# Windowed attention in cells of 256 queries and two heads, with q and k laid out by columns at launch, high and low halves on 128 rows, and bias and maximum on VectorE

## The chip, the cores and the metric

One core of a Trainium2 chip. The metric is the device time of one execution in microseconds (us); lower is better. The profiler's record of one execution (the trace) is read through a page and through questions put to it. PE is TensorE, DVE is VectorE, ACT is ScalarE, POOL is GpSimd, SP is SyncE; PEld are TensorE's weight loads.

## The reference, cut to what matters

```python
def _attn_ref(q, k, v, n_global, n_local):          # q, k, v: (2, 8, 768, 64); n_global 8, n_local 96
    scores = scale * np.matmul(q, k.transpose(0, 1, 3, 2))
    rel = pos[:, None] - pos[None, :]
    is_global = pos[None, :] < int(n_global)
    is_local = (rel >= 0) & (rel < int(n_local))
    keep = is_global | is_local
    dist = np.where(is_global & ~is_local, float(n_local), np.abs(rel).astype(np.float32))
    scores = scores - slopes[:, None, None] * dist
    scores = np.where(keep, scores, -1e9)
    a = np.exp(scores - np.max(scores, axis=-1, keepdims=True))
    return np.matmul(a / (np.sum(a, axis=-1, keepdims=True) + 1e-09), v)
```

Its output, 1536 tokens of 512, then goes through a gated MLP (a mix of each token with the one before it, products with w_k, w_v and w_r) and through a normalized MLP (w_ch1, w_ch2). All of it is float32; the kernel gets float32 accuracy from fp32r products by splitting each operand in a high half (the value rounded to fp32r) and a low half (the rest) and adding three products: high with high, high with low, low with high.

## The kernel before

**Attention** works on pairs, one batch entry and two heads each: 8 pairs, each in six tiles of 128 queries, 48 tiles n in all. `load_qk` and `load_v` on SyncE bring a pair in token order, in pieces of 256 bytes. TensorE turns q and k (`pe_qk_transposes`); ScalarE and VectorE split them into halves (`act_split`, `dve_split`); GpSimd copies the columns of keys that a tile sees from its neighbours (`pool_far`, L447). A tile sees 232 keys: 8 global ones, 96 before the tile and its own 128; the first tile of a pair sees 128. `pe_scores` (L539 to L542) makes the scores of both heads in one group of four products of 464 columns: the bias by a bf16 identity, then the three products of halves, each with a contraction over the two heads' 128 rows in which the other head's rows of k are zero. `dve_maximum` (L919) takes the negated maximum, `act_exp` (L744) the exponentials of each head, `pe_prob_transposes` turns them, `act_pT` and `dve_pT` evict the turned tiles, `pe_weighted` (L575, L576) multiplies by v, with a column of ones that gives the sum. A plain f32 product of `pe_weighted` appears in the trace as two instructions. `dve_norm` divides, `pe_x_transposes` turns the result into xT, which holds the tokens by columns.

**Order.** Every engine runs a loop over i, one tile per step, written out by hand: scores of tile i, transposes of tile i - 2, value products of tile i - 3. The split of pair p + 1 is spread over the tiles of pair p. The pairs come whole, so block 0 of the tokens (the first 256 of both entries) is complete only when the last pair has begun.

**The matmul stage** follows: 78 units of weights (`load_unit`, split by `act_weights` L758 and `pool_weights` L453) in three blocks of 512 tokens. Its first unit, k0, needs the mix of block 0 (`act_mix`, `dve_mix`, `act_mix_hi`, `dve_mix_lo` L953); the mix of its first four slices is placed at i = 41, 42 and 53.

Of the kernel before, what the change touches and what calls it, by code (L numbers as in the profile page):

```python
# [14 lines left out]
P = 128  # L15
# [3 lines left out]
def windowed_attention_mlp(nc, q, k, v, n_global, n_local, mu_k, mu_r, w_k, w_v, w_r, g_ln, w_ch1, w_ch2, out):  # L19
# [16 lines left out]
    TILES = PAIRS * NT  # L36
    GROUPS = TILES // 3
    assert (B, H, D, C, FK, FC, NT) == (2, 8, 64, 4, 8, 16, 6) and TB == 512

    with ExitStack() as ctx:  # L40
# [12 lines left out]
        ident_b = sb("ident_b", [P, P], BF16)  # L53
        mean_r = sb("mean_r", [P, P], F32R)
        muk, mur, omk, omr, gln = (sb(n, [P, C]) for n in ("muk", "mur", "omk", "omr", "gln"))
        eps, zero = sb("eps", [P, 1]), sb("zero", [P, 1])
# [12 lines left out]
        q_raw = [ab(f"q_raw{i}", [P, NT, 2, D]) for i in range(2)]  # L69
        k_raw = [ab(f"k_raw{i}", [P, NT, 2, D]) for i in range(2)]  # L70
        v_cur = [ab(f"v_cur{i}", [P, NT, 2, D + 1]) for i in range(2)]
        v_far = [ab(f"v_far{i}", [G + L, NT, 2, D + 1]) for i in range(2)]
        q_hi, q_lo = ([ab(f"{n}{i}", [P, S], F32R) for i in range(2)] for n in ("q_hi", "q_lo"))
        k_hi, k_lo = ([ab(f"{n}{i}", [P, 2, NT, WG], F32R) for i in range(2)] for n in ("k_hi", "k_lo"))
        probs = [ab(f"probs{i}", [P, 2, WG]) for i in range(3)]
        pT = [ab(f"pT{i}", [P, 2, 2, P]) for i in range(2)]
        ntop = ab("ntop", [P, 2, 2])
        x_tok = [ab(f"x_tok{i}", [P, 3, 2, D]) for i in range(2)]
        den = ab("den", [P, 6])
        rel = ab("rel", [P, W])  # L80
        dist = ab("dist", [P, WG])
        dist0 = ab("dist0", [P, P])
# [4 lines left out]
        bias = ab("bias", [P, H, WG], BF16)  # L87
        bias0 = ab("bias0", [P, H, P], BF16)
# [32 lines left out]
        def flat(a):  # L121
# [3 lines left out]
        pool_const, const, tab, pool_tab = (sem(n) for n in ("pool_const", "const", "tab", "pool_tab"))  # L125
        d_const, d_counts = sem("d_const"), sem("d_counts")
        d_qk = [[sem(f"d_qk{part}{slot}") for slot in range(2)] for part in range(4)]
        d_v = [sem(f"d_v{slot}") for slot in range(2)]
        q_hi_done, k_hi_done, k_own, k0_hi, k0_lo, k_far = (sem(n) for n in ("q_hi_done", "k_hi_done", "k_own", "k0_hi", "k0_lo", "k_far"))
        t_full, t_free = sem("t_full"), sem("t_free")  # L130
        s_full, top, probs_done, pT_full, pT_act, pT_dve, pv_done, den_done, norm = (
            sem(n) for n in ("s_full", "top", "probs_done", "pT_full", "pT_act", "pT_dve", "pv_done", "den_done", "norm"))
# [15 lines left out]
        POOL_IDENT, POOL_REL, POOL_COL, POOL_ZERO, POOL_ONES, POOL_FIRST_ZEROS, POOL_ALL = 2, 3, 4, 5, 9, 13, 17  # L148
        C_COPIES, C_ZEROS, C_DIST0, C_ALL = 9, 13, 24, 29
        TAB_HEADS, TAB_ALL, POOL_TAB_ALL = 4, 6, 12  # L150
# [3 lines left out]
        LAG_T, LAG_V, LAG_X = 2, 3, 7  # L154
        PARTS = {1: 0, 2: 2, 4: 1, 5: 3}
        T_USE = {("qk", 0, part): n for n, part in enumerate((0, 2, 1, 3))}
        Q_SPLIT, K_SPLIT = {(0, 0): 1, (0, 1): 2}, {(0, 2): 1, (0, 3): 2}
        for i in range(TILES + LAG_X):
            pair, t = divmod(i, NT)
            if i < TILES and t in PARTS and pair + 1 < PAIRS:  # L160
                T_USE[("qk", pair + 1, PARTS[t])] = len(T_USE)
                splits = Q_SPLIT if PARTS[t] < 2 else K_SPLIT
                splits[(pair + 1, PARTS[t])] = len(splits) + 1
            if i >= LAG_X and (i - LAG_X) % 3 == 2:
                T_USE[("x", (i - LAG_X) // 3)] = len(T_USE)
        T_USES = len(T_USE)

        def t_bank(use):
            return bank[:, T_BANK[use % 2], :]

        def qk_part(pair, part):
            return (q_raw if part < 2 else k_raw)[pair % 2], 3 * (part % 2)

        def score_view(n):
            w = WG if n % NT else P
            return bank[:, S_BANK[n % 2], 0:2 * w].rearrange("p (u w) -> p u w", u=2)
# [4 lines left out]
        def on_dve(n):  # L181
            return n % 3 == 2 and n < TILES - 1

        PT_ACT = [sum(not on_dve(m) for m in range(n + 1)) for n in range(TILES)]
        PT_DVE = [sum(on_dve(m) for m in range(n + 1)) for n in range(TILES)]

        def own_keys(x, pair, u, t0):
            return x[pair % 2][u * D:(u + 1) * D, u, t0:t0 + 3, G + L:WG]

        def far_copies(x, pair, part):  # L190
            tile = x[pair % 2]
            own = tile[:, :, :, G + L:WG].bitcast(F32)
            to, fr = (slice(1, 4), slice(0, 3)) if part == 2 else (slice(4, NT), slice(3, NT - 1))
            copies = [(tile[:, :, to, G:G + L], own[:, :, fr, P - L:P])]
            if part == 2:
                copies.append((tile[:, :, 1:NT, 0:G], own[:, :, 0:1, 0:G].broadcast_to([P, 2, NT - 1, G])))
            return copies

        def far_count(pair, part):
            return 6 * (pair - 1) + (4 if part == 2 else 6)  # L200

        def zeros_like(x):
            return zero[:, :].unsqueeze(2).unsqueeze(3).broadcast_to(list(x.shape))
# [37 lines left out]
        def branch(eng, chosen, general):  # L241
            with eng.If(chosen > 0):
                eng.wait_ge(t_free, T_USES)
                eng.wait_ge(x_lo, C)
                general(eng)
                eng.wait_ge(chain, GEN_END)
# [143 lines left out]
        def load_qk(sp, pair):  # L390
            b, hp = divmod(pair, NP)
            if pair >= 2:
                sp.wait_ge(k_own, pair - 1)
            for part in (0, 2, 1, 3):
                tile, t0 = qk_part(pair, part)
                src = q if part < 2 else k
                for u in range(2):
                    sp.dma_start(tile[:, t0:t0 + 3, u, :], src[b, 2 * hp + u, t0 * P:(t0 + 3) * P, :].rearrange("(t p) d -> p t d", p=P)
                                 ).then_inc(d_qk[part][pair % 2], 16)

        def load_v(sp, pair):
            b, hp = divmod(pair, NP)
            slot = pair % 2
            if pair >= 2:
                sp.wait_ge(pv_done, NT * (pair - 1))
            else:
                sp.wait_ge(pool_const, POOL_ONES)
            for u in range(2):
                h = 2 * hp + u
                sp.dma_start(v_cur[slot][:, :, u, 0:D], v[b, h, :, :].rearrange("(t p) d -> p t d", p=P)).then_inc(d_v[slot], 16)  # L410
                sp.dma_start(v_far[slot][G:G + L, 1:NT, u, 0:D],
                             v[b, h, P - L:P - L + (NT - 1) * P, :].rearrange("(t p) d -> p t d", p=P)[0:L]).then_inc(d_v[slot], 16)
                sp.dma_start(v_far[slot][0:G, 1:NT, u, 0:D],
                             v[b:b + 1, h, 0:G, :].rearrange("o g d -> g o d").broadcast_to([G, NT - 1, D])).then_inc(d_v[slot], 16)
# [14 lines left out]
        def sync(sp):  # L429
            load_qk(sp, 0)  # L430
            for pair in range(PAIRS):
                load_v(sp, pair)
                if pair + 1 < PAIRS:
                    load_qk(sp, pair + 1)
                if pair == 3:
# [7 lines left out]
        def pool_far(po, pair, part):  # L443
            po.wait_ge(t_free, T_USE[("qk", pair, part)] + 1)
            for x in (k_hi, k_lo):
                for to, fr in far_copies(x, pair, part):
                    po.tensor_tensor(to, fr, zeros_like(fr), ALU.add).then_inc(k_far, 1)  # L447
# [6 lines left out]

        def pool_zeros(po, n, x, u, t0):
            po.wait_ge(pool_const, n)
            po.memset(x[D - u * D:P - u * D, u, t0:NT, :].bitcast(F32), 0.0).then_inc(pool_const, 1)

        def gpsimd(po):
# [6 lines left out]
            po.memset(zero[:, :], 0.0).then_inc(pool_const, 1)  # L466
            for n, x in enumerate((v_cur[0], v_far[0], v_cur[1], v_far[1])):
                po.wait_ge(pool_const, POOL_ZERO + n)
                po.memset(x[:, :, :, D:D + 1], 1.0).then_inc(pool_const, 1)
            po.wait_ge(pool_const, POOL_ONES)  # L470
            po.wait_ge(const, C_DIST0)
            for h in range(2, H):
                slope = 2.0 ** (-8.0 * (h + 1) / H)
# [13 lines left out]
            for pair in range(1, PAIRS):  # L487
                pool_far(po, pair, 2)
                pool_far(po, pair, 3)
# [655 lines left out]
```

## Time and profile before

| | |
|---|---|
| median of 3 runs | 584.79 us (584.6 to 585.89) |
| the profiled execution | 586.39 us, its span (first to last instruction) 584.6 us |
| busy over the span | PE 97%, PEld 80%, DVE 43%, ACT 46%, POOL 41% |
| mean granted TensorE clock | 0.997 of full speed |

Times of an instruction are as the trace gives them; a row that ends in x3 is three instructions merged, with the time from the first one's start to the last one's end. Matmuls overlap: the time that one holds the queue is the distance of its start from the next one's start, not its own length. A chain of waits is followed back from the last instruction, at each step to what released it, or else to the instruction before it on its engine.

### The profile page before, as it was taken

The numbers are of one execution on the slowest core, as the hardware profiler recorded it, in microseconds if no ns is written. First come the engines' busy times: TensorE is split into PE (matmuls) and PEld (weight loads), VectorE is DVE, ScalarE is ACT, GpSimd is POOL, SyncE is SP. The second block draws the span as 40 slices with busy tenths as digits, with TensorE's granted clock in tenths as the row PEclk, the third lists the DMA queues.
The fourth block names the chain that finished last, engine by engine and source line by source line (L and its number), as shares of the span: only waits on it lengthen the run. The fifth ranks groups of instructions, "written<-read, shape, count | busy, mean of one in ns | idle before, by whom it ended". The sixth has DMA issues, their size and how long they took to land.

```text
span 584.6 us, 7606 instructions
## 1 busy us (share of the span) xinstructions
PE 566.0 (97%) x2808; PEld 470.3 (80%) x2808; DVE 251.4 (43%) x459; ACT 270.7 (46%) x483; POOL 238.5 (41%) x153
## 2 busy tenths in 40 slices
PE   3899999989999999999999999999999999999997
PEld 2799999986888878888888887888888888888886
DVE  6677777856618851331002796123234302322002
ACT  3566667745837764452211685545323222443210
POOL 5833333341443444343434443434434343434431
PEclk9999999989999999999999999999999999999999
DMA  9445644221233223233232432222322323432201
GB/s 169 85 100 138 172 99 102 46 72 39 74 107 102 80 76 105 72 109 102 79 108 83 170 106 75 89 92 76 105 109 73 102 78 109 144 109 74 107 36 73
DMA packets 91670, 56.14 MB, mean 96 GB/s; under 512 B 50160, under 2 KB 83952, under 8 KB 91632
## 3 DMA queue, kind: packets, MB, share of 16 engines
q1 hardware_dynamic: 88032, 52.47, 31.4%
q10 hardware_dynamic: 3600, 3.16, 1.6%
q8 instruction: 24, 0.39, 0.3%
q14 instruction: 14, 0.11, 0.1%
HBM read 52.47 MB, written 3.15 MB: 95 GB/s over the span
## 4 chain that ended last, share of the span: by engine, by line
PE 92%; DVE 3%; ACT 2%; issue 1%; POOL 1%; POOLq 0%; ACTq 0%; DVEq 0%
PE bank L620 13%; PE bank L675 8%; PE bank L678 8%; PE bank L609 8%; PE bank L674 8%; PE bank L607 8%; PE bank L612 5%; PE bank L614 5%; PE bank L636 4%; PE bank L639 4%; PE bank L635 4%; PE bank L576 3%; PE bank L575 3%; PE bank L505 2%; PE bank L542 1%; PE bank L540 1%
## 5 line engine op out<-in xcount | busy, mean ns | idle before, releaser
L453 POOL TENSOR_TENSOR wlo<-raw,whi 128x1024 fp32r<-128x1024 f32 x78 | 189.0, 2424 | 265.2 <-PE bank L620 156.0
L758 ACT ACTIVATE whi<-raw 128x1024 fp32r<-128x1024 f32 x78 | 82.4, 1057 | 90.5 <-PE bank L678 90.5
L979 DVE SCALAR_TENSOR_TENSOR up_lo<-bank,up_hi 128x512 fp32r<-128x512 f32 x48 | 33.2, 692 | 109.1 <-ACT up_hi L809 109.1
L607 PE MATMUL bank<-z_hi,whi 128*128 128x512 f32 x192 | 75.9, 395 | 0.0
L674 PE MATMUL bank<-whi,up_hi 128*128 128x512 f32 x192 | 75.7, 394 | 0.0
L678 PE MATMUL bank<-wlo,up_hi 128*128 128x512 f32 x192 | 75.7, 394 | 0.0
L609 PE MATMUL bank<-z_lo,whi 128*128 128x512 f32 x192 | 75.6, 394 | 0.0
L675 PE MATMUL bank<-whi,up_lo 128*128 128x512 f32 x192 | 75.6, 394 | 0.0
L809 ACT ACTIVATE up_hi<-bank 128x512 fp32r<-128x512 f32 x48 | 28.7, 598 | 74.9 <-PE bank L620 74.9
L612 PE MATMUL bank<-up_lo,whi 128*128 128x512 f32 x144 | 57.3, 398 | 1.0 <-DVE x_f L988 0.8
L614 PE MATMUL bank<-up_lo,whi 128*128 128x512 f32 x144 | 57.1, 397 | 0.4 <-DVE up_lo L953 0.4
L1012 DVE SCALAR_TENSOR_TENSOR x_tok<-bank,rstd,x_tok 128x512 f32<-128x512 f32 x12 | 9.0, 751 | 109.4 <-PE bank L678 109.4
L620 PE MATMUL bank<-z_hi,wlo 128*128 128x512 f32 x192 | 52.2, 393 | 0.0
L744 ACT ACTIVATE probs<-bank,ntop 128x232 f32<-128x232 f32 (+1 forms) x96 | 37.3, 446 | 28.8 <-DVE ntop L919 28.5
L620 PEld LDWEIGHTS bank<-z_hi,wlo 128*128 128x128 f32 x192 | 36.0, 188 | 8.6
L678 PEld LDWEIGHTS bank<-wlo,up_hi 128*128 128x128 f32 x192 | 36.0, 188 | 8.6
L675 PEld LDWEIGHTS bank<-whi,up_lo 128*128 128x128 f32 x192 | 36.1, 188 | 8.5
L674 PEld LDWEIGHTS bank<-whi,up_hi 128*128 128x128 f32 x192 | 36.1, 188 | 8.4
L609 PEld LDWEIGHTS bank<-z_lo,whi 128*128 128x128 f32 x192 | 36.1, 188 | 8.3
L607 PEld LDWEIGHTS bank<-z_hi,whi 128*128 128x128 f32 x192 | 36.0, 188 | 8.2
L447 POOL TENSOR_TENSOR k_hi<-k_hi,zero 128x576 fp32r<-128x576 f32 (+2 forms) x21 | 16.2, 788 | 61.4 <-DVE k_lo L899 61.4
L620 PE MATMUL bank<-up_lo,wlo 128*128 128x512 f32 x144 | 39.1, 393 | 0.0
(122 smaller groups left out, 1008.0 us busy)
## 6 DMA issues: line engine op xcount, KB each, us to landing
raw<-in_moe_w_ch SPq DMA_DIRECT2D x48, 512.0 KB, 3.3
raw<-in_moe_w_k SPq DMA_DIRECT2D x12, 512.0 KB, 3.5
raw<-in_moe_w_v SPq DMA_DIRECT2D x12, 512.0 KB, 3.6
q_raw<-in_q SPq DMA_DIRECT2D x32, 96.0 KB, 2.6
k_raw<-in_k SPq DMA_DIRECT2D x32, 96.0 KB, 2.5
v_cur<-in_v SPq DMA_DIRECT2D x16, 192.0 KB
raw<-in_moe_w_r SPq DMA_DIRECT2D x6, 512.0 KB, 3.7
out<-x_tok ACTq DMA_DIRECT2D x12, 256.0 KB, 2.4
```

Source lines behind the costliest of these rows:

```text
L453: po.tensor_tensor(wlo[u % 2][:, :], raw[u % NW][:, :], whi[u % NW].bitcast(F32), ALU.subtract).then_inc(w_lo, 1)
L607: pe.matmul(o, hi[:, a], z_hi[:, c, :], start=c == 0, stop=False, skip_group_check=True)
L609: pe.matmul(o, hi[:, a], z_lo[:, c, :], start=False, stop=False, skip_group_check=True)
L612: pe.matmul(o, hi[:, a], xm_hi[:, n, :], start=c == 0, stop=False, skip_group_check=True)
L614: pe.matmul(o, hi[:, a], xm_lo[:, n, :], start=False, stop=False, skip_group_check=True)
L620: ins = pe.matmul(o, lo[:, a], x, start=False, stop=c == C - 1, skip_group_check=True)
L674: pe.matmul(o, up_hi[:, f, ts], hi[:, w], start=f == 0, stop=False, skip_group_check=True)
L675: pe.matmul(o, up_lo[:, f, ts], hi[:, w], start=False, stop=False, skip_group_check=True)
L678: ins = pe.matmul(o, up_hi[:, f, ts], lo[:, w], start=False, stop=end, skip_group_check=True)
L744: ac.activation(probs[n % 3][:, u, 0:w], o[:, u, :], ACT.Exp, bias=ntop[:, n % 2, u:u + 1]).then_inc(probs_done, 1)
L758: ac.activation(whi[u % NW], raw[u % NW][:, :], ACT.Copy).then_inc(w_hi, 1)
L979: ve.scalar_tensor_tensor(up_lo[:, tile, :], g_bank(use), 0.0, up_hi[:, tile, :].bitcast(F32), ALU.max, ALU.subtract).then_inc(up_lo_done, 1)
```

## The change

A cell is one block of 256 queries of one pair; there are 24, in the order block 0 of all pairs, block 1, block 2. On the host q and k are laid out by columns, with the two heads side by side, the same 64 rows twice on 128 partitions (`qk_cells`, 630 KB per cell), and v by rows (`v_cells`). For q the upper 64 rows stay the high half and the lower 64 become the low half; for k the high half stands on all 128 rows in one tile and the low half on all 128 in another. One product of q with k's high half then gives high with high plus low with high, and the second one, with k's low half, gives high with low plus low with low: two products of 232 columns per head. VectorE adds the bias table, takes the minimum of the negated sum and writes it for ScalarE's exponential. Each tile belongs to one of three tables: first, odd, even.

```diff
+        def load_cell(sp, c):
+            if c >= 3:
+                sp.wait_ge(q_lo_done, c - 2)
+                sp.wait_ge(k_lo_done, c - 2)
+            sp.dma_start(qk_raw[c % 3][:, :], qk_cells[c]).then_inc(d_qk[c % 3], 16)
+            if c >= 3:
+                sp.wait_ge(pv_done, 2 * (c - 2))
             else:
                 sp.wait_ge(pool_const, POOL_ONES)
+            sp.dma_start(v_cell[c % 3][:, :, :, 0:D], v_cells[c]).then_inc(d_v[c % 3], 16)
...
         def sync(sp):
+            for c in range(CELLS):
+                load_cell(sp, c)
+                if c == 16:
                     for u in range(NW):
                         load_unit(sp, u)
...
+        def pool_lo(po, c):
+            raw_c, slot = qk_raw[c % 3], c % 2
+            low = slice(D, P)
+            po.wait_ge(q_hi_done, c + 1)
+            po.tensor_tensor(qs[slot][low, :], q_of(raw_c)[low, :], qs[slot][low, :].bitcast(F32), ALU.subtract).then_inc(q_lo_done, 1)
+            po.wait_ge(k_hi_done, c + 1)
+            po.wait_ge(q_lo_done, c + 1)
+            po.tensor_tensor(k_lo[slot][:, :], k_of(raw_c), k_hi[slot][:, :].bitcast(F32), ALU.subtract).then_inc(k_lo_done, 1)
...
+            for c in range(CELLS):
+                po.wait_ge(k_lo_done, c)
+                pool_lo(po, c)
...
         def pe_scores(pe, n):
+            c, j = divmod(n, 2)
+            slot = c % 2
+            pe.wait_ge(q_lo_done, c + 1)
+            pe.wait_ge(k_lo_done, c + 1)
             if n >= 2:
+                pe.wait_ge(top, 2 * (n - 1))
+            o, keys = score_view(n), slice(j * P, j * P + WG)
+            for u in range(2):
+                queries = by_head(qs[slot][:, :])[:, u, j * P:(j + 1) * P]
+                pe.matmul(o[:, u, :], queries, by_head(k_hi[slot][:, :])[:, u, keys], start=True, stop=False, skip_group_check=True)
+                ins = pe.matmul(o[:, u, :], queries, by_head(k_lo[slot][:, :])[:, u, keys], start=False, stop=True, skip_group_check=True)
+            ins.then_inc(s_full, 1)
...
         def act_exp(ac, n):
             for u in range(2):
+                ac.wait_ge(top, 2 * n + u + 1)
+                p_u = probs[n % 3][:, u, 0:WG]
+                ac.activation(p_u, p_u, ACT.Exp, bias=ntop[:, n % 3, u:u + 1], scale=-1.0).then_inc(probs_done, 1)
 
         def act_pT(ac, n):
             ac.wait_ge(pT_full, n + 1)
+            if n >= 2:
+                ac.wait_ge(pv_done, n - 1)
+            ac.activation(pT[n % 2][:, :, :, :], pT_view(n), ACT.Copy).then_inc(pT_done, 1)
...
+        def dve_hi(ve, c):
+            slot = c % 2
+            ve.wait_ge(d_qk[c % 3], 16 * (c // 3 + 1))
+            ve.wait_ge(k_hi_done, c)
+            if c >= 2:
+                ve.wait_ge(s_full, 2 * (c - 1))
+            ve.tensor_copy(qs[slot][:, :], q_of(qk_raw[c % 3])).then_inc(q_hi_done, 1)
+            ve.tensor_copy(k_hi[slot][:, :], k_of(qk_raw[c % 3])).then_inc(k_hi_done, 1)
+
+        def dve_table(ve, n):
+            kind, hp = TABLES[n]
+            ve.wait_ge(const, C_EVEN if kind == "even" else C_DIST)
+            d = {"first": dist_first, "odd": dist, "even": dist_even}[kind]
+            for h in (2 * hp, 2 * hp + 1):
+                ve.tensor_scalar(table[kind][:, h, :], d[:, :], -2.0 ** (-8.0 * (h + 1) / H) * D ** 0.5, None, ALU.mult).then_inc(tab, 1)
+
+        def dve_maximum(ve, n):
+            kind, hp = table_of(n)
+            ve.wait_ge(s_full, n + 1)
+            ve.wait_ge(tab, 2 * TABLES.index((kind, hp)) + 2)
+            if n >= 3:
+                ve.wait_ge(pT_full, n - 2)
             else:
+                ve.wait_ge(pool_const, POOL_ALL)
+            for u in range(2):
+                ve.tensor_tensor_reduce(probs[n % 3][:, u, 0:WG], score_view(n)[:, u, :], table[kind][:, 2 * hp + u, :], -D ** -0.5, 3e38, ALU.add, ALU.min,
+                                        ntop[:, n % 3, u:u + 1]).then_inc(top, 1)
...
         def vector(ve):
             dve_setup(ve)
+            for i in range(TILES + LAG_X):
                 if i < TILES:
                     dve_maximum(ve, i)
+                if i % 2 == 0 and i // 2 + 1 < CELLS:
+                    dve_hi(ve, i // 2 + 1)
+                if i + 2 < len(TABLES):
+                    dve_table(ve, i + 2)
...
+                if i >= LAG_V and (i - LAG_V) % 2 == 1 and i - LAG_V < TILES:
+                    dve_norm(ve, (i - LAG_V) // 2)
...
+                if i in MIX_AT:
+                    dve_mix(ve, 0, MIX_AT.index(i), 1)
+                if i - 1 in MIX_AT:
+                    dve_mix_lo(ve, 0, MIX_AT.index(i - 1), 1)
```

`MIX_AT` is (36, 39, 42, 45): the mix of block 0 comes within the tiles. Gone are `load_qk`, `load_v`, `pe_qk_transposes`, `act_split`, `dve_split`, `pool_far`, `dve_pT` and the identity product of the bias. The high half of the first cell is made by ScalarE. The loops keep scores of tile i, transposes of i - 2 and value products of i - 3; a result is turned at i = 2c + 7.

## Rows read from the trace of the kernel before

**Rows 1.** Stretches: busy us (instructions) of PE, PEld, DVE, ACT, POOL; clock, DMA share, GB/s.
```profile
60.00:80.00 20.00, 19.96 (x157) 18.79 (x155) 15.14 (x35) 13.46 (x37) 5.45 (x8) 1.00 0.57 134
```
**Rows 2.** Chain of waits in order of time: start us, us, engine, tile, line.
```profile
36.07 0.39 PE bank L576 x4
...
91.38 0.40 PE bank L576 x4
```
**Rows 3.** The same chain, the end of attention and the first matmul unit.
```profile
135.20 0.70 DVE up_lo L953
135.94 0.50 PE bank L614
...
139.24 0.93 PE bank L620 x4
```
**Rows 4.** Instructions in order of time: start us, us, engine, line, tiles, shapes.
```profile
133.15 0.47 PE L612 MATMUL bank<-up_lo,whi 128*128 128x512 f32 x1
```
**Rows 5.** The same for PE, inside one tile.
```profile
83.55 0.28 PE L542 MATMUL bank<-k_hi,q_lo 128*128 128x256 f32 x1
83.67 0.27 PE L555 MATMUL bank<-ident,probs 128*128 128x128 f32 x1
...
84.10 0.33 PE L575 MATMUL bank<-v_far,pT 104*128 104x65 f32 x2
...
84.94 0.50 PE L513 MATMUL bank<-ident,x_tok 128*128 128x128 f32 x3
```
**Rows 6.** POOL: single instructions in order of time, then groups of 60 to 80 us.
```profile
300.60 2.40 POOL L453 TENSOR_TENSOR wlo<-raw,whi 128x1024 fp32r<-128x1024 f32 x1 [3.17 <-PE bank L678]
...
L447 POOL TENSOR_TENSOR k_hi<-k_hi,zero 128x384 fp32r<-128x384 f32 x2 | 1.7, 826 | 7.9 <-DVE k_lo L899 7.9
L447 POOL TENSOR_TENSOR k_hi<-k_hi,zero 128x576 fp32r<-128x576 f32 x1 | 1.1, 1146 | 5.5 <-DVE k_lo L899 5.5
```
**Rows 7.** DVE, 0 to 140 us, groups by shape: busy us, mean ns, idle before.
```profile
L919 DVE TENSOR_REDUCE ntop<-bank 128x2 f32<-128x464 f32 x40 | 25.2, 632 | 3.8 <-PE bank L542 3.4 <-issue 0.4
L919 DVE TENSOR_REDUCE ntop<-bank 128x2 f32<-128x256 f32 x8 | 3.3, 415 | 0.0
L908 DVE CAST k_lo<-k_lo 128x384 fp32r<-128x384 f32 x1 | 0.4, 359 | 0.0
L1020 DVE CAST mean_r<-m_a 128x128 fp32r<-128x128 f32 x1 | 0.2, 227 | 0.0
```
**Rows 8.** ACT, 0 to 140 us, groups by shape.
```profile
L744 ACT ACTIVATE probs<-bank,ntop 128x232 f32<-128x232 f32 x80 | 32.3, 463 | 27.2 <-DVE ntop L919 27.1
L781 ACT ACTIVATE up_lo<-x_f 128x512 fp32r<-128x512 f32 x4 | 2.4, 626 | 0.3 <-DVE x_f L948 0.3
L798 ACT ACTIVATE relu<-bank 128x512 f32<-128x512 f32 x1 | 0.6, 598 | 2.2 <-PE bank L620 2.2
```
**Rows 9.** DVE and POOL side by side, instructions in order of time.
```profile
22.62 2.56 POOL L457 MEMSET k_lo<- 64x1392 f32 x2
23.10 0.80 DVE L1066 TENSOR_SCALAR omk<-muk 128x4 f32<-128x4 f32 x1
...
115.83 1.93 DVE L953 TENSOR_TENSOR up_lo<-x_f,up_lo 128x512 fp32r<-128x512 f32 x2
115.87 1.33 POOL L447 TENSOR_TENSOR k_hi<-k_hi,zero 128x384 fp32r<-128x384 f32 x1 [4.75 <-DVE k_lo L899]
```
**Rows 10.** Two stretches as in rows 1, and the page's row of one weight transfer.
```profile
53.00:55.00 2.00, 2.00 (x18) 1.87 (x16) 1.95 (x5) 1.02 (x4) 2.00 (x3) 1.00 0.84 184
58.00:59.00 1.00, 1.00 (x9) 0.88 (x8) 0.77 (x2) 0.80 (x3) 0.00 (x0) 1.00 0.94 332
...
raw<-in_moe_w_k SPq DMA_DIRECT2D x12, 512.0 KB, 3.5
```
**Rows 11.** A wait of PE with what ended it, then the stretch behind it.
```profile
118.59 0.54 PE L575 MATMUL bank<-v_far,pT 104*128 104x65 f32 x2 [1.96 <-DVE pT L926]
...
120.00:122.00 2.00, 2.00 (x8) 1.66 (x9) 1.02 (x5) 0.93 (x3) 2.00 (x2) 0.50 0.09 8
```

More of the change, by code:

```diff
@@ L86, in windowed_attention_mlp @@
         m_a, m_b, m_c = ab("m_a", [P, W]), ab("m_b", [P, W]), ab("m_c", [P, W])
-        bias = ab("bias", [P, H, WG], BF16)
-        bias0 = ab("bias0", [P, H, P], BF16)
+        table = {kind: ab(f"table_{kind}", [P, H, WG], BF16) for kind in ("first", "odd", "even")}
         att.close()
@@ L155, in windowed_attention_mlp @@
[L155 to L165, printed above, removed]
@@ L178, in pT_view @@
         def pT_view(n):
             return bank[:, P_BANK[n % 2], :].rearrange("p (u s q) -> p u s q", u=2, s=2)
[L181 to L203, printed above, removed]
+        def o_view(c):
+            return bank[:, O_BANK[c % 2], 0:4 * (D + 1)].rearrange("p (a d) -> p a d", a=4)
+        def q_of(x):
+            return x[:, 0:2 * HB]
+        def k_of(x):
+            return x[:, 2 * HB:2 * (HB + KW)]
+        def by_head(x):
+            return x.rearrange("p (u n) -> p u n", u=2)
@@ L494, in gpsimd @@
                 pool_weights(po, u)
-        def pe_qk_transposes(pe, pair, part):
-            use = T_USE[("qk", pair, part)]
-            tile, t0 = qk_part(pair, part)
-            pe.wait_ge(d_qk[part][pair % 2], 32 * (pair // 2 + 1))
-            pe.wait_ge(pool_const, POOL_IDENT)
-            if use >= 2:
-                pe.wait_ge(t_free, use - 1)
-            for j in range(3):
-                ins = pe.transpose(t_bank(use)[:, j * P:(j + 1) * P], tile[:, t0 + j, :, :].rearrange("p u d -> p (u d)"), ident[:, :])
-            ins.then_inc(t_full, 1)
@@ L945, in dve_mix @@
+        def dve_mix(ve, blk, n0, count=2):
+            for n in range(n0, n0 + count):
                 c, m = n % C, 2 * C * blk + n
@@ L1124, in windowed_attention_mlp, with attention_cells @@
         block.sync(sync)
+def attention_cells(q, k, v):
+    B, H, S, D = q.shape
+    NB, NP, W, L, G = 3, H // 2, S // 3, 96, 8
+    own, far, glob = np.arange(W), np.arange(-L, 0), np.arange(G)
+    order, rows = [], []
+    for blk in range(NB):
+        first, ahead = blk * W + own, np.maximum(blk * W + far, 0)
+        order.append(np.concatenate([first[0:P - L], ahead, glob, first[P - L:W]]))
+        rows.append(np.concatenate([order[-1][0:P + G + L], np.zeros(P - G - L, order[-1].dtype), order[-1][P + G + L:]]))
+    q_c = q.reshape(B, NP, 2, NB, W, D).transpose(3, 0, 1, 5, 2, 4).reshape(NB * B * NP, D, 2 * W)
+    k_c = k[:, :, np.stack(order)].reshape(B, NP, 2, NB, -1, D).transpose(3, 0, 1, 5, 2, 4).reshape(NB * B * NP, D, -1)
+    qk = np.concatenate([q_c, k_c], axis=2)
+    v_c = v[:, :, np.stack(rows)].reshape(B, NP, 2, NB, 3, P, D).transpose(3, 0, 1, 5, 4, 2, 6)
+    return np.ascontiguousarray(np.concatenate([qk, qk], axis=1)), np.ascontiguousarray(v_c.reshape(NB * B * NP, P, 3, 2, D))
 _IN = ["q", "k", "v", "n_global", "n_local", "moe_mu_k", "moe_mu_r", "moe_w_k", "moe_w_v", "moe_w_r", "moe2_g_ln", "moe2_w_ch1", "moe2_w_ch2"]
```

439 lines of the change are left out of this document (135 added, 304 removed).

## The prediction

> **What bounds the kernel now.** I first cut the span into stages. In 60 to 80 us, the middle of attention, TensorE is busy throughout and no other engine passes 76% [rows 1]. The chain of waits in order of time gives the stage's beat: the same four products come back at 36.07 and at 91.38 us, four pairs later, so a pair of six tiles takes 13.83 us and a third of a pair, 256 queries of two heads, takes 4.61 [rows 2]. All of it is TensorE issuing. Attention ends raggedly: the mix of the first block is late, and the first matmul unit, k0, waits for VectorE until 135.94 [rows 3]. Its first product ran at 133.15 [rows 4], and seven had run before 135.94, worth 0.233 us each (0.93 for four [rows 3]); so the matmul stage acts as if it had started unhindered at 134.4. From there TensorE runs solid to the end, 584.6 - 134.4 = 450.2 us, and the change leaves its code alone. So the question is one number: when, after the change, TensorE can start k0.
>
> **Work per cell after the change, engine by engine.** A cell is 256 queries of two heads; there are 24. TensorE loses the q and k transposes and the bias product, and two products of 232 columns per head replace three of 464 for both. A product of 256 columns holds the queue for 0.12 us, a transpose for 0.11, and the eight value products take 0.84 together [rows 5]. Per cell: 8 x 0.12 + 8 x 0.11 + 2 x 0.84 + 2 x 0.11 = 3.7 us. No row has such a product under 256 columns: at best it keeps to the 0.11 of the others; at worst it is issued twice, as each plain f32 value product here is. I take 0.12, its nearest row. GpSimd gets the low halves: 512 columns of q, 720 of k. Its nearest row in kind, raw minus high to a low half, takes 2.40 us for 1024 columns; its copies by adding zero take 0.83 for 384 and 1.15 for 576, which is 1.67 ns a column plus 0.185 [rows 6]. With that fixed part the first row makes 2.16 ns a column, so 1.29 and 1.74 us, together 3.0; at the copies' rate 1.04 and 1.39. I take the first, since both inputs are full tensors here too. The Trainium skill (GPSIMD Engine Reference, section 3.1) puts an elementwise operation of two inputs there at about 2.6 cycles an element at 1.2 GHz, 2.17 ns: that is the first row's rate and not the copies'; by it the step below stays 5.6, by the copies' rate it would be 5.0. VectorE: a PSUM pass takes 0.63 for 464 columns and 0.41 for 256, so 0.39 for 232; the new pass of addition and minimum also writes an accumulator, which no row shows: 0.39 to 0.6 each, taken as 0.45. Copies within SBUF to fp32r take 0.36 for 384 and 0.23 for 128, so 0.42 for q and 0.53 for k [rows 7]. With about 0.8 for the division, 4 x 0.45 + 0.95 + 0.8 = 3.6 us. ScalarE: 4 exponentials at up to 0.46, two evictions of 512 columns at 0.60 and a copy [rows 8]: 3.5 us. Each engine is below 4.61. Were they overlapped, TensorE's 3.7 would set the beat.
>
> **They are not overlapped: the chain of a cell.** VectorE's program has dve_hi(c+1) behind dve_maximum(2c), which waits for the scores of tile 2c; GpSimd's pool_lo(c+1) waits for dve_hi(c+1); the scores of tile 2c+2 wait for pool_lo(c+1). In the old kernel the split of the next pair ran up to six tiles ahead; here it is one ring per cell, with nothing in it that can start early. Its steps: GpSimd's end to the first score product 0.08 (a hand-over of the size seen between GpSimd and VectorE), that product after its wait 0.50 less 280 columns at 2.4 GHz, 0.38 [rows 3], three more at 0.12: 0.82. Two passes of addition and minimum with the hand-over, 0.93. The q copy, 0.42. Hand-over and q low half 0.08 + 1.29. The k low half, which the program makes wait for q's, 0.05 + 1.74. That is 5.33, and the port that VectorE and GpSimd share comes on top. While GpSimd ran a memset from 22.62 (two in 2.56), a VectorE operation of 4 columns took 0.80 and ended as the first memset did; and GpSimd's 0.83 us copy took 1.33 beside two VectorE operations with two SBUF inputs [rows 9]. In the ring, VectorE's k copy starts just before GpSimd's q low half: between 0 and 0.45 us are lost, I take 0.25. Step: 5.6 us, bounds 4.6 and 6.4. The Trainium skill (SBUF — State Buffer, section "Who interferes with whom") says that the port is an exclusive lock for a whole instruction, and that a VectorE copy in its two-port mode shuts GpSimd out; the memset row agrees. By it the loss is the full 0.45, the step 5.8, and the time about 5 us longer; I keep 0.25, because the row of the stretched copy shows a delay and no full block.
>
> What stands behind the waits: TensorE's wait for pool_lo holds the transposes and value products of the tiles before it, which have 1.9 us of idle time to be made up in; dve_hi also waits for the cell's transfer, with the division and the next maximum behind it.
>
> **Transfers.** SyncE issues the qk block of cell c+1 behind the v block of cell c, which waits until the value products of cell c-3 are done, 1.8 us after the scores of tile 2c-2. Pieces of 256 bytes move at 184 GB/s and weights at 332 [rows 10]; so v, 196 KB, takes 1.0 us and qk, 630 KB, 2.0. A block of 512 KB lands 3.5 us after its issue [rows 10], of which 1.6 is moving, so some 1.9 is fixed. Landing: 1.8 + 1.9 + 1.0 + 2.0 = 6.7 us; dve_hi wants it at 5.6 + 0.82 + 0.93 = 7.4. Covered, with 0.7 spare; if the ring were shorter, this turn would hold it at about 4.85. Once it isn't covered: before qk block 17 SyncE now issues three weight units, 1.57 MB, 4.9 us of moving, so that block lands some 4 us late. In the old kernel the same three came beside a pair with time to spare.
>
> **Start, tables, end.** The qk block is asked for in the first microsecond and lands near 4.7; ScalarE's q copy takes 0.63 [rows 8], then the two low halves 3.1 with some lost port time: the first scores at 9.3. The bias tables (24 passes of VectorE, two a tile up to tile 9) run in two-port copies beside pool_lo: 0 to 5 us, I take 2. The mix moves to tiles 36 to 46 and costs nothing, since ScalarE and VectorE have 2 us a cell free; without that cover its last link, 0.7 to 1.5 us, would return. From the scores of tile 46 to k0 lie 0.8, two pairs of passes with a division between them (about 3.1), the last exponentials 0.5, transposes 0.5, eviction 0.75, value products 1.1, division 0.8 and the last transposes 0.3: 7.8.
>
> **The sum.** 9.3 + 23 x 5.6 + 4 + 2 + 7.8 = 151.9 us against 134.4: 17.5 later. The profiled execution took 586.39, its span 584.6; it becomes 603.9, and the median of the runs, 584.79 (0.3% under the profiled one), becomes 602.3. The two are equal at a step of 4.84 us.
>
> **Rivals.** (1) Faster by the same ring: GpSimd at the copies' rate, no port time lost, passes of 0.39. The ring is then 4.6, and the transfers' turn holds it at 4.85; with the start at 9.0, no loss for tables or weight units and 7.5 at the end, k0 starts at 128, with these losses at 134. Middle: k0 some 3.5 us earlier, 581. For it: the copies' rows; against it: the low-half row with two full inputs. (2) Faster outright: something lets the ring overlap, TensorE sets the beat: 9.3 + 23 x 3.7 + 7.8 = 102, 553 us. The written order speaks against it. (3) Slower still, by TensorE's clock: the ring leaves it idle 1.9 us a cell. After the one wait of that size before (1.96 us up to 118.59), the granted clock was 0.50 of full speed in 120 to 122, the 1.2 GHz level [rows 11]. If that comes back every cell, the four score products cost 0.5 more, the step is 6.1, and k0 starts 29 us later: 614. It decides once most gaps reach that length. (4) The narrow products are issued twice: 0.45 a cell, 612 us.
>
> **How the numbers follow.** Chances: forecast 0.48, rival (1) 0.20, (2) 0.06, (3) 0.20, (4) 0.06. About 0.2% is what a measurement of this kernel can tell from no change. Faster: all of (2), most of (1), a little of the forecast, 0.24; same 0.03; slower 0.73. The range takes in (1) at its middle, (3) and (4), with the step's upper bound nearly: 579 to 621; (2) and the tails are left out.
>
> **What would show it.** After the change, score products that come back every 5.6 us per cell; before them TensorE waiting for k_lo on GpSimd, 1.5 to 2 us each time; GpSimd rows near 1.3 and 1.75 us; q_lo or the k copy stretched where they meet; one longer wait for a transfer near tile 32; TensorE's share in the stage near 70%. Score products 0.12 apart, or 0.24, tell (4). I am wrong if TensorE is busy throughout the stage (2), if the GpSimd rows are near 1.0 and 1.4 (1), or if the granted clock is half in most of it (3).

## The result and the profile after

The changed kernel takes 629.27 us (median of four executions, 623.32 to 633.30) against 585.34 for the kernel before beside it: a ratio of 1.071, interval 1.063 to 1.079. It is slower, as forecast, but by 44 us instead of 17.5, and outside the range. Ratios here are made from a kernel's fast executions and medians from all, so the two can differ where its executions scatter.

The profiled execution took 629.54 us, its span is 627.7. First the end of attention, instructions in order of time on TensorE (start us, us, engine, line, operation, tiles, shapes, wait and what ended it):

```profile
177.15 0.44 PE L446 MATMUL bank<-ident,x_tok 128*128 128x128 f32 x2 [0.71 <-DVE x_tok L821]
177.66 0.47 PE L526 MATMUL bank<-up_lo,whi 128*128 128x512 f32 x1
```

k0 starts at 177.66 and runs unhindered; 627.7 - 177.66 = 450.0 us follow, the 450.2 of before. So the matmul stage is as it was, and all of the loss lies ahead of k0, where 134.4 stood [rows 3, 4]. Then stretches of attention (busy us and instructions of PE, PEld, DVE, ACT, POOL; granted clock, DMA share, GB/s), where before had one steady row [rows 1]:

```profile
40.00:50.00 10.00, 10.00 (x50) 10.00 (x49) 3.78 (x18) 3.58 (x9) 3.14 (x2) 0.50 0.41 136
50.00:60.00 10.00, 7.45 (x61) 7.00 (x59) 5.09 (x22) 6.06 (x14) 6.28 (x4) 0.94 0.55 145
...
100.00:110.00 10.00, 10.00 (x49) 10.00 (x49) 4.93 (x21) 4.45 (x11) 5.31 (x4) 0.50 0.27 84
110.00:120.00 10.00, 6.27 (x46) 6.03 (x44) 2.31 (x11) 4.40 (x9) 1.82 (x2) 0.84 0.98 321
120.00:130.00 10.00, 7.48 (x36) 7.51 (x37) 3.82 (x18) 5.73 (x11) 5.42 (x4) 0.50 0.25 77
130.00:140.00 10.00, 10.00 (x50) 10.00 (x50) 6.78 (x21) 5.42 (x12) 3.67 (x3) 0.50 0.27 91
```

The clock column goes up and down between 1.00 and 0.50, TensorE's two levels of 2.4 and 1.2 GHz. Where it says 0.50, TensorE is busy 10.00 of 10, but for 120 to 130, where it waits for a transfer; where it is near 1.00 it has gaps. At the low level that is not a chain of waits any more: TensorE's own work is the beat. One pair of tiles at that level:

```profile
152.04 0.54 PE L459 MATMUL bank<-k_hi,qs 128*128 128x232 f32 x1
152.38 0.41 PE L460 MATMUL bank<-k_lo,qs 128*128 128x232 f32 x1
...
153.02 1.05 PE L475 MATMUL bank<-ident,probs 128*128 128x128 f32 x4
153.87 0.53 PE L489 MATMUL bank<-v_cell,pT 104*128 104x65 f32 x2
...
155.75 0.54 PE L459 MATMUL bank<-k_hi,qs 128*128 128x232 f32 x1
...
159.15 0.54 PE L459 MATMUL bank<-k_hi,qs 128*128 128x232 f32 x1
```

From 152.04 to 159.15 lie two tiles, a cell's worth of work, 7.11 us with no wait: transposes 0.21 apart, the value products of a tile 1.6, about twice what they take at the full clock [rows 5]. The clock falls six times in attention, each time behind a long wait of TensorE or inside one: of 2.42 us that ended at 33.95, of 2.71 at 78.48, of 2.56 at 149.37, and of 2.24 to 6.25 the other three.

```profile
33.95 0.38 PE L459 MATMUL bank<-k_hi,qs 128*128 128x232 f32 x1 [2.42 <-issue]
...
149.37 0.34 PE L459 MATMUL bank<-k_hi,qs 128*128 128x232 f32 x1 [2.56 <-issue]
```

It comes back 7 to 24 us after each fall, while TensorE works.

A wait for a transfer is the other new thing. In the chain of waits, with the piece that carries the transfer:

```profile
110.99 7.56 DMA qk_raw<-in_qk_cells
118.55 0.02 issue
118.58 0.44 DVE qs L787
```

The 23 steps from one GpSimd q subtraction to the next (L407) run from 5.30 to 11.46 us, mean 6.69; the 11.46 is the one behind this block, whose issue came behind the three weight units.

### The profile page after: what moved, and what is told of

The parts are those of the page before. It is cut to its first block, busy times and chain, and to the rows that moved or that the text cites. A ratio compares the mean times of both kernels' runs of the same rounds, so it can differ in the third digit from the quotient of the medians.

```text
span 627.7 us, 7656 instructions
## 1 busy us (share of the span) xinstructions
PE 583.9 (93%) x2760; PEld 495.7 (79%) x2760; DVE 250.2 (40%) x597; ACT 270.4 (43%) x448; POOL 266.0 (42%) x140
## 4 chain that ended last, share of the span: by engine, by line
PE 83%; DMA 5%; DVE 3%; issue 3%; POOL 3%; ACT 0%; SPq 0%; POOLq 0%; DVEq 0%
PE bank L534 12%; PE bank L589 7%; PE bank L521 7%; PE bank L588 7%; PE bank L523 7%; PE bank L592 7%; PE bank L526 5%; PE bank L528 5%; DMA qk_raw<-in_qk_cells 5%; PE bank L550 4%; PE bank L553 4%; PE bank L549 4%; PE bank L475 3%; PE bank L490 3%; PE bank L489 3%
## 5 line engine op out<-in xcount | busy, mean ns | idle before, releaser
L459 PE MATMUL bank<-k_hi,qs 128*128 128x232 f32 x96 | 37.8, 405 | 38.8 <-issue 24.5
L407 POOL TENSOR_TENSOR qs<-qk_raw,qs 64x512 fp32r<-64x512 f32 x24 | 34.1, 1422 | 81.8 <-DVE qs L787 77.6
L459 PEld LDWEIGHTS bank<-k_hi,qs 128*128 128x128 f32 x96 | 25.9, 270 | 41.7 <-issue 41.7
L645 ACT ACTIVATE pT<-bank 128x512 f32<-128x512 f32 x48 | 28.6, 596 | 66.3 <-PE bank L475 66.3
L639 ACT ACTIVATE probs<-probs,ntop 128x232 f32<-128x232 f32 x96 | 41.2, 479 | 22.9 <-DVE ntop L806 22.9
L490 PE MATMUL bank<-v_cell,pT 128*128 128x65 f32 x192 | 49.3, 349 | 0.0
L489 PE MATMUL bank<-v_cell,pT 104*128 104x65 f32 x192 | 46.2, 333 | 0.0
L410 POOL TENSOR_TENSOR k_lo<-qk_raw,k_hi 128x720 fp32r<-128x720 f32 x24 | 41.6, 1732 | 3.8 <-POOL qs L407 0.5
```

The source lines that it names most:

```text
L489: pe.matmul(dst, pT[n % 2][0:G + L, u, 1, :], v_c[0:G + L, other, u, :], start=True, stop=False)
L490: ins = pe.matmul(dst, pT[n % 2][:, u, 0, :], v_c[:, near, u, :], start=False, stop=True)
```

## The experiments

**The copies earlier, or the blocks earlier.** Two edits of the ring's neighbours, each alone. The first puts dve_hi(c+1) behind the maximum of tile 2c-1, out of the ring; the second asks for the qk block of cell c+2 ahead of the v block of cell c.

```
+            dve_hi(ve, 1)
...
-                if i % 2 == 0 and i // 2 + 1 < CELLS:
-                    dve_hi(ve, i // 2 + 1)
+                if i % 2 == 1 and (i + 3) // 2 < CELLS:
+                    dve_hi(ve, (i + 3) // 2)
```

> One edit on the changed kernel: VectorE makes the high halves of cell c+1 behind the maximum of tile 2c-1 instead of tile 2c, so that the ring of one cell is opened. The theory that the order on VectorE alone sets the step (5.3 us at the full clock) gives TensorE's own 3.8 us a cell and about 560 us. The theory that the transfers stand right behind it (a qk block is issued behind a v block that waits for the value products of three cells before, and lands 4.8 us later) gives a step of 5.6 us still, with VectorE now waiting for the block in nearly every cell, and 615 to 632 us.

Measured: 625.91 us, ratio 1.069 (1.065 to 1.072). The ring is broken and nothing is gained: VectorE now waits for qk blocks instead, 51.9 us in 16 waits (10.5 in 7 before the edit), and TensorE's mean clock is 0.913 of full speed, against 0.927.

```
+            load_qk(sp, 0)
+            load_qk(sp, 1)
             for c in range(CELLS):
-                load_cell(sp, c)
+                if c + 2 < CELLS:
+                    load_qk(sp, c + 2)
+                load_v(sp, c)
```

> One edit on the changed kernel: SyncE issues the qk block of cell c+2 ahead of the v block of cell c, so that no qk block waits behind value products. The theory that late transfers make the steps over 5.4 us gives 5.3 us in every cell, TensorE's clock at the full level in most of them, and about 590 us. The theory that the ring's idle time lets TensorE's clock fall, and that at the lower level TensorE's own work of 7.1 us a cell sets the beat, gives the lower level as often as without the edit, only the waits for transfers (10.5 us in all) gone: 612 to 625 us.

Measured: 612.09 us, ratio 1.044 (1.039 to 1.049). That is the lower edge of the second theory, though the clock falls three times instead of six. No wait for a q and k block is left, and from 39.2 to 117.7 us the clock stays at 1.00. There the ring can be read by itself, one cell of it (PE, DVE and POOL of the same cell, then stretches):

```profile
106.13 0.35 PE L465 MATMUL bank<-k_hi,qs 128*128 128x232 f32 x1 [1.36 <-issue]
...
106.85 0.40 DVE L812 CUSTOM_DVE_ANT_0 probs<-bank,table_even 128x232 f32<-128x232 f32 x1 [2.43 <-PE bank L466]
107.17 0.08 DVE L812 DVE_READ_ACCUMULATOR2_ANT ntop<- 128x1 f32 x1
...
107.49 0.42 DVE L793 CAST qs<-qk_raw 128x512 fp32r<-128x512 f32 x1
107.83 0.53 DVE L794 CAST k_hi<-qk_raw 128x720 fp32r<-128x720 f32 x1
...
108.06 1.44 POOL L413 TENSOR_TENSOR qs<-qk_raw,qs 64x512 fp32r<-64x512 f32 x1 [2.03 <-DVE qs L793]
109.64 1.71 POOL L416 TENSOR_TENSOR k_lo<-qk_raw,k_hi 128x720 fp32r<-128x720 f32 x1
...
111.45 0.34 PE L465 MATMUL bank<-k_hi,qs 128*128 128x232 f32 x1 [1.37 <-issue]
```
```profile
60.00:80.00 20.00, 14.24 (x124) 13.41 (x123) 10.03 (x47) 11.12 (x27) 12.44 (x8) 1.00 0.52 153
...
120.00:130.00 10.00, 10.00 (x49) 10.00 (x49) 5.97 (x18) 5.23 (x12) 5.66 (x4) 0.50 0.42 120
```

The ring is 0.72 + 0.64 + 0.57 + 1.58 + 1.81 = 5.32 us, with TensorE at 71%, as the forecast described it. Waits of 1.36 and one of 1.70 did not drop the clock here for 70 us; behind one of 1.88 that ended at 117.31 it fell, and TensorE then worked without a gap at 7.1 us a cell for 24 us.

**Keeping TensorE busy.** The old kernel had no gaps, so a rival reason for the low clock is simply the gap. Fourteen unread products of 128 columns fill it:

```
+        def pe_fill(pe, n):
+            pe.wait_ge(top, 2 * (n - 1))
+            for _ in range(14):
+                pe.matmul(score_view(n)[:, 0, 0:P], mean_r[:, :], mean_r[:, :], start=True, stop=True, skip_group_check=True)
```

> The changed kernel with its ring and its transfers as they are, and 14 products of 128 columns whose result nothing reads, put on TensorE ahead of the scores of each even tile: they fill its idle time of 1.6 us a cell. The theory of the clock gives the full level throughout, steps of 5.4 to 5.6 us apart from the one wait behind the weight units, and 592 to 604 us. If the clock is only a symptom of late data, the steps stay as they are, or grow by 1.5 us of added work where TensorE is the bound, and the time is 630 to 660 us.

Measured: 675.37 us, ratio 1.149 (1.139 to 1.159), above both ranges.

```profile
62.94 0.35 PE L464 MATMUL bank<-k_hi,qs 128*128 128x232 f32 x1 [1.34 <-issue]
...
50.00:60.00 10.00, 9.72 (x89) 9.61 (x88) 4.53 (x21) 5.20 (x12) 4.29 (x4) 1.00 0.45 137
60.00:70.00 10.00, 8.66 (x51) 8.55 (x50) 4.19 (x19) 3.84 (x9) 5.84 (x4) 0.67 0.47 141
70.00:80.00 10.00, 10.00 (x50) 10.00 (x49) 3.00 (x13) 2.97 (x7) 3.14 (x2) 0.50 0.30 83
...
140.00:150.00 10.00, 10.00 (x49) 10.00 (x49) 3.00 (x13) 4.82 (x9) 4.15 (x3) 0.50 0.28 74
```

One wait of 1.34 us that ended at 62.94, and the clock stayed at 0.50 to the end of attention, with TensorE busy 10.00 of 10 from 70 to 210, 10.1 us a cell; it rose at 223.9, behind the first products of 512 columns of the matmul stage. So being busy was not enough to bring the clock back here. In the changed kernel it did come back in the middle of the same work without the filler, 7 to 24 us after each fall; what made the difference is not shown. The Trainium skill (TensorE: Matmul & The Clock Gate, section "HAM oscillation — how this bites in real kernels") puts such a clock down to TensorE's waits and advises to keep it busy. The falls behind waits agree; these 140 us at 0.50 without a wait do not.

The same place, filled with six products of 512 columns:

```
+            for _ in range(6):
+                pe.matmul(bank[:, S_BANK[n % 2], :], mean_r[:, :], qs[(n // 2 - 1) % 2][:, :], start=True, stop=True, skip_group_check=True)
```

> The ring of a cell is unchanged (5.3 us at the full clock in the runs so far), and ahead of the scores of every even tile TensorE gets six products of 512 columns that nobody reads (1.3 us at the pitch of 0.21 us per 512 columns that the matmul stage shows at the full clock), in the bank that these scores overwrite. Theory one (what keeps the clock up is how much TensorE streams in long products; the filler of 14 short products did not do it because they were short): the clock stays at 1.00 through most of attention, the steps are 5.3 to 5.5, the tail is 7.8, and the time is 595 to 608 us with the transfers' waits of the changed kernel still in. Theory two (no filler holds the level once it has fallen; at 0.50 TensorE's own work sets the beat): the clock falls at a wait of the first 70 us, a cell then takes 7.1 + 2.6 = 9.7 us, and the time is 650 to 680 us.

Measured: 614.8 us, ratio 1.050 (1.047 to 1.053): 23 times some 1.4 us of work that nobody reads (the matmul stage's products stand 0.23 apart, not 0.21) make the kernel 12.5 us faster than the changed kernel (2.1% of 586). The stretches:

```profile
60.00:70.00 10.00, 9.73 (x77) 8.72 (x77) 4.88 (x22) 5.20 (x12) 4.84 (x4) 1.00 0.44 138
...
100.00:110.00 10.00, 5.44 (x41) 4.78 (x40) 2.90 (x13) 3.97 (x9) 3.19 (x3) 1.00 0.79 268
110.00:120.00 10.00, 8.68 (x38) 8.42 (x39) 3.00 (x13) 5.07 (x10) 4.37 (x3) 0.56 0.27 84
120.00:130.00 10.00, 9.48 (x71) 8.61 (x69) 6.39 (x25) 5.76 (x14) 4.72 (x3) 0.93 0.25 83
```

The clock is 1.00 from the start to 110, falls once, at the end of 4.58 us of waiting for the block that stands behind the weight units, and is back soon after 120. The time is above the 595 to 608 expected by 7: of the steps, one of 9.96 holds that wait and one of 9.36 the low clock behind it, and the tail took 10.9 instead of 7.8.

**The forecast's own chain, alone.** The long filler, the early blocks and the weight units one by one behind the v blocks of cells 12, 14 and 16: the ring is untouched, the clock and the transfers are out of the way.

```
-                if c == 16:
-                    for u in range(NW):
-                        load_unit(sp, u)
+                if c in (12, 14, 16):
+                    load_unit(sp, (c - 12) // 2)
```

> The changed kernel with its ring untouched, the two disturbances beside it taken away: the q and k blocks come two cells ahead of use and the weight units one by one, so that nothing waits for a transfer, and six unread products of 512 columns stand ahead of the scores of every even tile, which the run before this showed to hold the clock. Theory one (the forecast's chain of a cell was right, and what it missed was the clock and the transfers): 23 steps of 5.35 to 5.7 us from a first GpSimd subtraction at 7.4, the last scores 3.4 behind the last of them, a tail of 7.8, so k0 at 143 to 150 and 593 to 600 us, under the 602.3 of the forecast. Theory two (there is a further loss in the ring that the low clock only hid): steps above 5.8 at the full clock and over 604 us.

Measured: 604.02 us (601.86 to 606.19), ratio 1.029 (1.026 to 1.032); the forecast's 602.3 to 584.79 is 1.030.

```profile
98.74 1.43 POOL L412 TENSOR_TENSOR qs<-qk_raw,qs 64x512 fp32r<-64x512 f32 x1 [2.03 <-DVE qs L801]
104.08 1.44 POOL L412 TENSOR_TENSOR qs<-qk_raw,qs 64x512 fp32r<-64x512 f32 x1 [2.03 <-DVE qs L801]
...
100.00:110.00 10.00, 10.00 (x75) 8.86 (x75) 4.96 (x25) 7.19 (x16) 5.64 (x5) 1.00 0.74 211
```
```profile
141.06 0.34 PE L469 MATMUL bank<-k_hi,qs 128*128 128x232 f32 x1
...
144.38 2.24 DVE L847 TENSOR_TENSOR up_lo<-x_f,up_lo 128x512 fp32r<-128x512 f32 x1 [0.50 <-ACT up_lo L693]
...
152.66 0.77 PE L536 MATMUL bank<-up_lo,whi 128*128 128x512 f32 x1
```

The granted clock is 1.00 in every ten microseconds to 140. The quiet steps are 5.33 to 5.38, a little under 5.6; the first four, 5.86 to 7.64, and a tail of 11.6 from the last cell's scores to k0 give that back. The first ones stand beside the tables, and TensorE's score products are 0.21 apart until 26 us, with the filler ahead of them; the 7.64 ends behind such a filler. So neither theory holds whole: the ring has no further loss, and start and tail are longer than the forecast had them. The forecast's total also holds 4 us for a wait that this kernel doesn't have, so that the two totals agree is in part luck.

**Out of the ring with everything.** Copies, blocks and units early together:

> Three edits on the changed kernel: the high halves one tile earlier, the qk blocks two cells ahead, and the three weight units issued singly behind the v blocks 12, 14 and 16 instead of together behind 16. If order and transfers together make the ring, and the ring makes the idle time and with it the lower clock, then TensorE's own work sets the beat: 3.8 to 4.3 us a cell, the full clock, k0 at 105 to 117 us, 555 to 568 us, below the kernel before. If something else holds the cell (port time of VectorE and GpSimd, ScalarE's order), 4.6 us or more a cell and 575 us or more.

Measured: 589.85 us, ratio 0.993 (0.989 to 0.997). But for one far out the executions spread over 24 us, and their median lies above the 586.42 of before, so no gain is shown; the time lies in the second theory's range. In the trace VectorE is busy 9.9 of 10 from 10 to 40 us, and TensorE works at 0.50 from 39 to 84. To see whether VectorE's work beside GpSimd does it, the next kernel takes the work off VectorE that stood against GpSimd: ten of the twelve tables go to ScalarE, and VectorE's part of a mix comes one tile later.

```
             for h in (2 * hp, 2 * hp + 1):
+                if n >= 2:
+                    ve.activation(table[kind][:, h, :], d[:, :], ACT.Copy, scale=-2.0 ** (-8.0 * (h + 1) / H) * D ** 0.5).then_inc(tab_a, 1)
+                    continue
...
                 if i in MIX_AT:
-                    dve_mix(ve, 0, MIX_AT.index(i), 1)
+                    pass
                 if i - 1 in MIX_AT:
-                    dve_mix_lo(ve, 0, MIX_AT.index(i - 1), 1)
+                    dve_mix(ve, 0, MIX_AT.index(i - 1), 1)
```

> The kernel with the copies behind the maximum before, the q and k blocks two cells ahead and the weight units one by one, in which VectorE was busy 9.9 of 10 us from 10 to 40 us because its tables took 1.35 to 1.54 us a pair beside GpSimd instead of 0.46: here ten of the twelve tables are made by ScalarE, the four small copies for the third kind of table come at tile 9, and VectorE's part of the four mixes comes one tile later, where its input has long been written. Theory one (TensorE's waits of 1.2 to 1.5 us, which came from these places, are what the clock falls after): without them the clock stays up for most of attention, the steps are 3.75 to 4.2, attention ends at 105 to 120 us, and the time is 555 to 575 us. Theory two (the clock falls on its own account in a stage of such short products): the steps alternate between 3.75 and 7.1 as before, and the time is 580 to 600 us.

Measured: 577.65 us, ratio 0.987 (0.983 to 0.992), just above the range of the first theory. The clock is 1.00 until 110, in the middle without a gap, and near the end it falls:

```profile
60.00:80.00 20.00, 19.94 (x183) 19.73 (x181) 16.39 (x70) 15.93 (x38) 17.14 (x11) 1.00 0.93 283
...
110.00:120.00 10.00, 8.77 (x43) 8.80 (x44) 5.25 (x21) 6.22 (x14) 2.67 (x1) 0.55 0.33 107
```
```profile
107.53 5.14 POOL L421 TENSOR_TENSOR wlo<-raw,whi 128x1024 fp32r<-128x1024 f32 x2
...
107.93 2.52 DVE L846 TENSOR_TENSOR up_lo<-x_f,up_lo 128x512 fp32r<-128x512 f32 x1 [0.66 <-ACT up_lo L684]
...
111.23 0.53 PE L464 MATMUL bank<-k_hi,qs 128*128 128x232 f32 x1 [1.69 <-DVE ntop L819]
```

The step is 3.72 us in the middle, TensorE's own sum (the forecast's 3.7, its second rival). This one fall comes at 111.0, inside the wait of 1.69 us that a single mix made: 2.52 us beside GpSimd's weight unit, where the same operation took 0.69 at 92.67. Two more edits, the weight units behind the last mix and cell 1's copies ahead of the counts:

> The kernel with the tables on ScalarE once more, with two changes: VectorE's copies of cell 1 come ahead of its wait for the counts (they were done at 14.1 and TensorE stood still for 4.75 us behind them), and GpSimd's first two weight units come behind the last of the four early mixes, one of which took 2.52 us beside them instead of 0.69. No filler. Theory one (each of the waits of 1.2 to 1.7 us at 97 to 111 came from mixes that stood against GpSimd; the one behind the weights is gone, and the clock falls later or not at all): attention ends 5 to 10 us earlier, 567 to 573 us. Theory two (the mixes against the k subtractions are enough to let the clock fall near the end): it falls again within the last 25 us of attention, and the time is 573 to 578 us.

Measured: 582.51 us, above both ranges, with a spread of 21 us; ratio 0.979 (0.973 to 0.985). The earlier copies were a mistake: they stand against GpSimd's first cell, and the first maximum came at 16.6 instead of 14.0. The same with two long products ahead of each step from tile 36 on:

> As the kernel of the same call without a filler, with two unread products of 512 columns (0.43 us at the full clock) on TensorE ahead of every tile from tile 36 on and in every step behind the last tile, where the mixes make TensorE wait. Theory one (long products hold the clock through waits of this size): 1.00 to the end of attention and into the matmul stage, which began with 4.9 us of products at 0.50; the last 15 us of attention take 8 to 9, and the time is 560 to 568 us, 4 to 8 below the run without a filler. Theory two (where the steps are set by VectorE's mixes the clock costs nothing, and the filler adds 0.43 us to each of 12 tiles): the same as without it or up to 5 us slower.

Measured: 570.79 us, ratio 0.973 (0.972 to 0.975): above the 560 to 568 expected, and 2.7% faster than the kernel before. From 100 to 120 TensorE is busy 20.00 of 20 at 1.00. The last pair puts cell 1's copies back, without and with long products at both ends:

```
+            if n == 0:
+                pe.wait_ge(const, 5)
+            for _ in range(30 if n == 0 else 16 if n == 2 else 2):
+                pe.matmul(bank[:, T_BANK[1], :], mean_r[:, :], mean_r[:, :].unsqueeze(1).broadcast_to([P, 4, P]), start=True, stop=True, skip_group_check=True)
```

> The kernel with the tables on ScalarE (577.65 us), its copies of cell 1 back behind the tables, and GpSimd's first two weight units behind the four early mixes; no filler. In the earlier profiles TensorE's first products stood 0.21 us apart, as at the low level, from 10.6 us until 22 to 38 us, whatever the granted clock in the rows said there. Theory one (the length of that slow start is left to chance in a kernel with such short products): single runs spread over 8 us or more between about 566 and 582. Theory two (the slow start has a fixed length): they agree within 2 us, at 570 to 575.

> The kernel of the same call without a filler, with unread products of 512 columns on TensorE at both ends of attention: 30 of them before the first scores (TensorE stood still there until 10.6 us), 16 ahead of tile 2, two ahead of each of the tiles 3 to 8, and two ahead of each step from tile 36 on. Theory one (long products raise the clock at the start as they hold it later): the scores of the first cell stand 0.11 us apart instead of 0.21, the steps of cells 2 to 6 are 3.7 to 5 us, the clock stays up to the end, the runs agree within 2 us, and the time is 560 to 567 us. Theory two (the start is not TensorE's: VectorE's constants and tables set it): first products at 0.11, the steps as without the filler, and 568 to 573 us.

Measured: without filler 573.81 us, ratio 0.975 (0.970 to 0.980), executions at 569.6 to 584.3, a spread as the first theory had it; with it 571.44, ratio 0.975 (0.973 to 0.978), all five within 1.7 us. Single executions without it were 1.8 faster, so the filler buys evenness and costs a little; the 560 to 567 expected was too hopeful. The starts of the two, first without:

```profile
10.61 0.53 PE L465 MATMUL bank<-k_hi,qs 128*128 128x232 f32 x1 [10.61 <-POOL k_lo L415]
...
20.00:30.00 10.00, 10.00 (x49) 10.00 (x48) 4.51 (x19) 7.02 (x20) 5.39 (x5) 1.00 0.57 159
```
```profile
1.57 9.11 PE L459 MATMUL bank<-mean_r 128*128 128x512 f32 x30 [1.57 <-POOL ident L426]
10.68 0.34 PE L477 MATMUL bank<-k_hi,qs 128*128 128x232 f32 x1
10.86 0.28 PE L478 MATMUL bank<-k_lo,qs 128*128 128x232 f32 x1
...
20.00:30.00 10.00, 10.00 (x82) 9.63 (x82) 7.49 (x30) 8.52 (x23) 7.42 (x6) 1.00 0.74 211
```

## Why the direction was right and the size wrong

The sum came out 25.8 us short: k0 at 177.66 instead of 151.9. By its own terms:

- **Start, 9.3:** the first scores ran at 9.83. Right to half a microsecond.
- **The ring, 5.6:** 5.32 at the full clock. GpSimd's two steps, 1.58 and 1.81 with hand-overs, are what was worked out from [rows 6], with the 0.25 for the port in the first (1.59 and 1.82); the passes of addition and minimum are shorter, 0.40 and 0.08 for the accumulator's read at a pitch of 0.32. The port cost GpSimd's q step 0.17 (1.26 for the first cell, whose copies ScalarE makes, against 1.43); the forecast took 0.25. VectorE's k copy (107.83 to 108.36) and that step overlap for 0.30 us, so a loss of the whole overlap, as by the Trainium skill's full block (SBUF — State Buffer, section "Who interferes with whom"), is not what the trace shows; the mix of 2.52 us against 0.69, behind a weight unit that had begun before it, agrees with it.
- **Narrow products:** 0.11 apart at the full clock, as the transposes of [rows 5], and issued once. The fourth rival is out.
- **Transfers:** the wait behind the weight units is there, as forecast. The 0.7 us to spare for the other blocks held only while the clock did: seven waits, 10.5 us in all. (The turn of the transfers works out at 6.7 - 0.82 - 0.93 = 4.95, not 4.85; that moves only the first rival, by 2 us.)
- **The steps in sum:** 23 x 5.6 + 4 + 2 = 134.8 was forecast, 153.8 measured, 19.0 more. This is the step that failed. The forecast had the low clock as its third rival, at 0.20, and priced it at 0.5 a cell, since only the four score products stood on the chain; the transposes and value products were to be "made up in" 1.9 us of idle time. At 0.50 that time is gone: the work of a cell goes from 3.7 to 7.1, passes the ring, and TensorE sets the beat. Worked out whole, the rival is a step of 7.1, so k0 at 9.3 + 163.3 + 14.0 (the tail as measured) = 186.6 and 637 us, or 630 with the forecast's tail of 7.8; the measured mean step, 6.69, lies between the two levels.
- **The tail, 7.8:** 14.0, 6.2 more, at 0.50 for most of it. With the clock held but for its last 3 us it was still 11.6, part of it one mix of 2.24 us beside GpSimd's weight units, which the forecast had as free.

How the loss divides is shown by the three ratios to the kernel before: 1.071 as changed, 1.050 with the clock held by long products, 1.029 with the transfers out of the way as well. So the clock is worth about 12 us, the transfers about 12 (part of them through the clock, since the long waits stood ahead of its falls), and the forecast's ring, with its start and tail as they came out, the remaining 17. The split hangs on the order: with the blocks early first, the ratio goes from 1.071 to 1.044, 16 us for the transfers, and 9 are left for the clock.

Open: what decides the fall, and what the return. Waits of 1.36 us left the clock at 1.00 for 70 us in one kernel, and one of 1.34 was followed by a fall in another; in the kernel with the copies ahead of the counts it fell at 111.9 behind one of 0.80. The runs don't separate the wait from the work around it.

## What to carry to other kernels

Price a lower clock on an engine's whole work, not on the part that stands on today's critical chain: with half the speed another engine's ring may stop being the bound. A change that cuts TensorE's work and leaves it waiting in short gaps should be judged with the granted clock of each stretch beside it; unread long products in the gaps tell in one run about how much of the loss is the clock; short ones did the opposite here. And where two engines share a port, look at moving the work (tables to ScalarE, weight units behind the mixes) and not only its order: that, with the copies out of the ring and the blocks asked for earlier, turned 7% slower into some 2.5% faster.

## What the runs showed of the hardware

- TensorE's low level lasted for 160 us in one kernel (63.5 to 223.9), with TensorE busy 10.00 of 10 for 140 of them, in a stage of products of 65 to 232 columns and f32 transposes; in the changed kernel, with less of the same work, it ended 7 to 24 us after each fall. With six products of 512 columns a cell the stage stayed at 1.00 to 111 us, and after its one fall it was back within about 10 us.
- Ahead of the first fall in a trace, the granted clock in the rows says 1.00 even where TensorE's pitch is that of the low level: without filler it got through 49 products from 20 to 30 us, as at 0.50, against 82 with the long products at the start. There the pitch of the products tells the level and the clock column doesn't.
- The same VectorE operation of 512 columns (L846 with the tables on ScalarE) took 0.69 to 2.52 us, the longest beside GpSimd's weight unit; the pass of addition and minimum with one input in PSUM averaged 0.39 to 0.40 us with each of its tables.
